# Reordering side work in a fused hash attention and two-stage MLP: token sums, hinge evacuations, and one pair of output weights

## The edit

Four things are moved; no work is added or removed.

1. The token sums for the groups of the first MLP's second batch and of the second MLP's first batch (`sum_ahead`, k = 0, 1, 2) go from the sets 3, 4, 5 of a group to its sets 4, 6, 8, all of them gate sets. In the attention, the first of GpSimd's token sums (`first_sum`) go from steps 4, 7, 10 to 1, 4, 7.
2. In the first hinge set of a group, ScalarE's relu and square of a tile now stand in a row, and the evacuation of the next set's product 0 follows them instead of standing between them.
3. On VectorE, in that same set, `add_hinge(t)` comes before the evacuation of the next set's product 1 instead of after it.
4. One pair of the second output weights is loaded at set 27 instead of 26 and rounded at set 26 instead of 25, and the pair before it is narrowed at set 26 instead of 25.

```diff
+        def wo2_rounded(f):
+            return WO2 + 2 * f + (WO2 + 2 * f == N1 + 1)
+
+        def wo2_split(f):
+
+            return WO2 + 2 * f + 2 + (WO2 + 2 * f + 2 == N1 + 1)
+
+        def wo2_loaded(f):
+            return WO2 + 2 * f + 1 + (WO2 + 2 * f == N1 + 1)
...
-                if WO2 < n <= WO2 + T2 and n % 2 == 0:
-                    f = (n - WO2 - 1) // 2
-                    sp.wait_ge(wo_split, T1 // 2 + f)
-                    load_wo(wo2_v, f)
+                for f in range(T2 // 2):
+                    if n == wo2_loaded(f):
+                        sp.wait_ge(wo_split, T1 // 2 + f)
+                        load_wo(wo2_v, f)
...
-                if i == NP - 3 and u in (4, 7, 10):
-                    first_sum(0 if u == 4 else 2, (u - 7) // 3)
+                if i == NP - 3 and u in (1, 4, 7):
+                    first_sum(0 if u == 4 else 2, u // 7)
...
-                if WO2 + 1 < n <= WO2 + T2 + 1 and n % 2:
-                    f = (n - WO2 - 2) // 2
-                    low_wo(T1 // 2 + f, f, (narrow2(2 * f), narrow2(2 * f + 1)))
+                for f in range(T2 // 2):
+                    if n == wo2_split(f):
+                        low_wo(T1 // 2 + f, f, (narrow2(2 * f), narrow2(2 * f + 1)))
...
-            def hinge_relu(t):
+            def hinge_part(t):
                 act.wait_ge(clamped, t - TILES1 + 1)
                 act.activation(tile(t), tile(t), ACT.Relu, bias=minus_one).then_inc(hinge_parts, 1)
-
-            def hinge_square(t):
                 act.activation(tmp[:, :], tmp[:, :], ACT.Square, bias=half, scale=0.5).then_inc(hinge_parts, 1)
-
-            def hinge_part(t):
-                hinge_relu(t)
-                hinge_square(t)
...
-                if n - 1 not in FIRSTS:
-                    first_product(n)
+                first_product(n)
                 if n in FIRSTS:
                     round_w(n + 1)
                     empty_y(g - 1)
-
-                    hinge_relu(t)
-                    first_product(n + 1)
-                    hinge_square(t)
+                    hinge_part(t)
                     return
...
-                if n < WO2 + T2 and n % 2 and not ahead:
-                    round_wo2(n)
+                for f in range(T2 // 2):
+                    if n == wo2_rounded(f):
+                        round_wo2(f)
...
-                if g < 3 and n - FIRSTS[g] in (3, 4, 5):
-                    sum_x(g + 1, n - FIRSTS[g] - 3)
+                at = (4, 6, 8) if g < 2 else (3, 4, 5) if g == 2 else ()
+                if n - FIRSTS[g] in at:
+                    sum_x(g + 1, at.index(n - FIRSTS[g]))
...
                 empty(n, 4)
-                sum_ahead(n)
                 empty(n, 5)
                 if n - 1 in FIRSTS or n + 1 in FIRSTS:
...
                 empty(n, 6)
+                add_hinge(t)
                 if n in FIRSTS:
                     empty(n + 1, 1)
-                add_hinge(t)
                 clamp(t + 1)
```

More of the change, by code:

```diff
@@ L961, in round_wo, with round_wo2 @@
                 last.then_inc(wo_high, 1)
-            def round_wo2(n):
-                f = (n - WO2) // 2
+            def round_wo2(f):
                 if f < T1 // 2:
@@ L1039, in value_set @@
                     round_wo(f, (narrow(2 * f + 1), narrow(2 * f)))
-                if n >= WO2 and not ahead:
-                    round_wo2(n)
+                for f in range(T2 // 2):
+                    if n == wo2_rounded(f) and not ahead:
+                        round_wo2(f)
                 if ahead:
@@ L1048, in value_set @@
                     round_x(g, 5)
-                    if n >= WO2:
-                        round_wo2(n)
+                    for f in range(T2 // 2):
+                        if n == wo2_rounded(f):
+                            round_wo2(f)
             def hinge_set(n):
```

## The program it belongs to

```python
mask = q_bucket[:, :, :, None] == k_bucket[:, :, None, :]
scores = np.where(mask, scale * q @ k.T, -1e9)
attn_out = softmax(scores) @ v                      # (2, 8, 768, 64) -> x (1536, 512)
gate = 1.0 / (1.0 + np.exp(-(x @ w_gate)))
x = gate * (x @ w_val) @ w_out                      # d_ff 1536
h = x @ w_in                                        # d_ff 2048
g = np.where(h >= 1, h, np.where(h <= -1, 0.0, (h + 1) ** 2 / 4))
out = g @ w_out2
```

## Where the time went without the edit

| what | value |
|---|---|
| measured, median of 3 | 792.55 us |
| profiled execution: its own time, its span | 792.82 us, 790.7 us |
| TensorE matmul busy (PE) | 775.2 us, 98% of the span |
| TensorE weight load busy (PEld) | 717.3 us, 91% |
| VectorE busy (DVE) | 551.3 us, 70% |
| GpSimd busy (POOL) | 538.5 us, 68% |
| ScalarE busy (ACT) | 461.5 us, 58% |
| granted TensorE clock, whole span | 1.00 |
| matmul busy in 0 to 20 us and in 780 to 791 us | 15.83 us of 20, 7.41 us of 11 |
| matmul busy in 20 to 300 us | 275.10 us of 280 |
| matmul busy in 412 to 515 us | 102.88 us of 103 |
| matmul busy in 538 to 550 us, the start of the hinge groups | 10.65 us of 12 |

### Profiler output for the unedited kernel

The page is one execution under the profiler, slowest core; times in us unless marked ns, Lnnn a source line. Parts: engine busy times, 40 slices in busy tenths (PEclk is TensorE's granted clock), DMA queues, the critical chain, the costliest instruction groups (busy, mean ns, idle before and its releaser), DMA issues.

```text
span 790.7 us, 12182 instructions
## 1 busy us (share of the span) xinstructions
PE 775.2 (98%) x4403; PEld 717.3 (91%) x4403; DVE 551.3 (70%) x862; ACT 461.5 (58%) x731; POOL 538.5 (68%) x533
## 2 busy tenths in 40 slices
PE   7999999999999999999999999999999999999998
PEld 6899999998989999999899999988899988899996
DVE  5888888888888666555765655577677776766554
ACT  4888988988997443344453334356455465634443
POOL 4567667778889988877596977747756755465420
PEclk9999999999999999999999999999999999999999
DMA  6895586385100222022021211121121011201002
GB/s 146 181 197 131 136 168 141 79 163 131 55 1 1 80 81 81 29 78 80 27 81 54 80 54 63 44 80 54 32 77 54 29 51 40 95 27 54 1 1 80
DMA packets 61930, 60.08 MB, mean 76 GB/s; under 512 B 28384, under 2 KB 51632, under 8 KB 61872
## 3 DMA queue, kind: packets, MB, share of 16 engines
q1 hardware_dynamic: 61712, 59.32, 28.5%
q10 hardware_dynamic: 160, 0.00, 0.0%
HBM read 37.75 MB, written 3.15 MB: 52 GB/s over the span
## 4 chain that ended last, share of the span: by engine, by line
PE 79%; DVE 6%; ACT 6%; issue 4%; POOL 4%; DMA 0%; SPq 0%; DVEq 0%; POOLq 0%; ACTq 0%
PE ps L748 12%; PE ps L749 11%; PE ps L750 11%; PE ps L777 8%; PE ps L789 5%; PE ps L790 5%; PE ps L788 5%; PE ps L778 4%; PE ps L714 4%; ACT ph L906 2%; PE ps L731 2%; PE ps L732 2%; PE ps L702 2%; DVE probs L1207 2%; PE ps L705 2%
## 5 line engine op out<-in xcount | busy, mean ns | idle before, releaser
L748 PE MATMUL ps<-xop,wset 128*128 128x384 f32 x560 | 191.0, 341 | 4.1 <-DVE u L1282 2.1
L749 PE MATMUL ps<-xop,wset 128*128 128x384 f32 x560 | 189.3, 338 | 0.0
L750 PE MATMUL ps<-xop,wset 128*128 128x384 f32 x560 | 188.8, 337 | 0.0
L1282 DVE TENSOR_TENSOR u<-ps,u 128x384 f32<-128x384 f32 x144 | 79.6, 553 | 109.0 <-PE ps L750 108.3
L516 POOL TENSOR_TENSOR wset<-stage,wset 128x512 fp32r<-128x512 f32 x39 | 56.5, 1448 | 112.7 <-ACT wset L953 112.7
L748 PEld LDWEIGHTS ps<-xop,wset 128*128 128x128 f32 x560 | 105.2, 188 | 18.0 <-issue 3.8
L1218 DVE TENSOR_TENSOR pl<-ps,ph 128x768 fp32r<-128x768 f32 x96 | 91.5, 954 | 26.5 <-ACT ph L906 25.4
L749 PEld LDWEIGHTS ps<-xop,wset 128*128 128x128 f32 x560 | 105.4, 188 | 3.5
L491 POOL TENSOR_SCALAR probs<-probs,small 128x768 f32<-128x768 f32 x96 | 88.4, 927 | 24.9 <-DVE small L1212 22.1
L750 PEld LDWEIGHTS ps<-xop,wset 128*128 128x128 f32 x560 | 105.2, 188 | 0.0
L522 POOL TENSOR_TENSOR wset<-wsum,wset 128x1024 fp32r<-128x1024 f32 x39 | 95.3, 2443 | 0.0
(11 more groups left out here) (134 smaller groups left out, 1710.4 us busy)
## 6 DMA issues: line engine op xcount, KB each, us to landing
stage<-in_moe_w_in_dram SPq DMA_DIRECT2D x16, 512.0 KB, 3.6
stage<-in_moe_w_out_dram SPq DMA_DIRECT2D x14, 512.0 KB, 3.6
stage<-in_moe_w_gate_dram SPq DMA_DIRECT2D x12, 512.0 KB, 4.3
stage<-in_moe_w_val_dram SPq DMA_DIRECT2D x12, 512.0 KB, 3.5
ops<-qh SPq DMA_DIRECT2D x15, 384.0 KB, 5.3
ops<-kh SPq DMA_DIRECT2D x28, 192.0 KB, 5.1
qn<-in_q_dram SPq DMA_DIRECT2D x16, 192.0 KB, 4.5
kn<-in_k_dram SPq DMA_DIRECT2D x16, 192.0 KB, 5.0
```

The source lines that it names most:

```text
L748: pe.matmul(dst, high[:, c, :], high_x(r)[:, c, :], start=(c == 0), stop=False)
L749: pe.matmul(dst, high[:, c, :], low_x(r)[:, c, :], start=False, stop=False)
L750: last = pe.matmul(dst, low[:, c, :], high_x(r)[:, c, :], start=False, stop=(c == 1))
L1282: dve.tensor_tensor(dst, bank(n, r), other, ALU.add).then_inc(e_dve, 1)
```

## Measured

Change in run time: -0.51%.

The change made the kernel faster: 788.58 us, median of 5 runs (787.32 to 789.12), against 792.5 us before (791.66 to 793.6). The ratio is 0.9949, 95% interval [0.9938, 0.996]. The predicted 792.1 us with its range of 790.8 to 793.7 did not hold it. The profiled execution of after took 787.32 us, and its span is 785.2 us.

What follows compares the result with a forecast made beforehand. The prediction took the matmul engine as the bound where the change acts. It summed 792.55 - 0.3 - 0.2 to about 792.1 us, with a range of 790.8 to 793.7.

Steps and rivals of the forecast that it cites:

- The ceiling of 3.9 us: Whole span: products wait for VectorE 2.1 us and 1.8 us, taken as the most reordering could give, apart from the attention.
- new and removed wait nearly cancel: Hinge start: a new wait of some 0.7 us against a shrinking later wait of 0.91 us; net gain 0 to 0.5 us.
- The new wait: Hinge start: product 0 is emptied at about 544.7 instead of 543.65, so the set's third product waits some 0.7 us more.
- The shorter clamp: Hinge start: GpSimd's narrowing of 2.84 us leaves the stretch where a clamp took 1.55 us; may give some 0.4 us back.
- 0.2 us back: VectorE's token sums, up to 2.9 us each: hidden before and after, costing only part of 2.1 us in short waits.
- should be neutral: Attention: moving the shifted sums was expected to neither gain nor lose time.

## Looking back

### Why the prediction was wrong

The prediction had the right bound and the right places, and the wrong sizes. It forecast 0.5 us of gain; 3.9 us were measured, ratio 0.9949.

**The main cause.** The time came from TensorE's late starts, 4.6 us of them in the trace, and over half of that (2.6 us) from VectorE and GpSimd getting out of each other's way, at the first hinge start and behind two value sets. Putting only two narrowing instructions of GpSimd back at their old place in the kernel after lost 1.6 us at the first hinge start (789.71 us against 788.58): beside them VectorE's clamp took 1.55 us instead of 0.56, and relu, square, addition and evacuations are a chain behind it. The new order is needed for that gain as well: moving the pair of weights alone gave 0.96 us there. Moving the token sums alone gained 1.45 us (791.2 us against 792.69), moving GpSimd's sums in the attention 0.91 us, and the new order of relu, square and addition 0.6 us at the second hinge start.

**The ceiling of 3.9 us.** The prediction took the sum of the listed waits of products for VectorE as the most that reordering could give. It was too low as a ceiling: matmul records overlap, 0.34 us long and 0.17 us apart, so each listed wait is about 0.16 us short and small ones are missing. The wait listed as 0.91 us at the hinge start cost 1.07 us; all late starts of 0.1 us and more between 250 and 780 us sum to 7.8 us before, and to 4.3 us over the same matmuls after. It was not what failed in the forecast, since even of the 3.9 us only 0.5 was claimed.

**The hinge start, "new and removed wait nearly cancel": the step that failed.** The new wait, for the late evacuation of product 0, was put at 0.7 us. It is 0.2 us in the kernel after. The prediction worked it out from times at which the clamp still took 1.55 us, though it said itself that the narrowing beside it would leave. Both changes have to be worked out on one timeline. With the order alone the waits did cancel in the first hinge group (1.14 us lost, 1.18 gained); with the pair of weights moved as well, 1.5 us were gained there. The shorter clamp, put at 0.4 us, gave 0.96 us by itself. The prediction had 0 to 0.5 us for the hinge starts, and 2.2 us came.

**The second hinge start was left out of the sum.** Its clamp was 0.56 us before as well (at 668.28), and the new order alone gained 0.6 us there. Both halves of the order are needed: with only ScalarE's (relu and square in a row) the kernel took 792.97 us, with only VectorE's (the addition first) 792.76, against 792.35 before. The addition used to stand behind the evacuation of product 1, which waits for that of product 0, so a square that ends earlier is of no use by itself, and an addition put in front of a late square only waits.

**The token sums, "0.2 us back".** They gave 1.45 us. The prediction read the sums of 2.3 to 2.9 us, and those stood in gate sets already in the kernel before; the ones that cost were shorter, 1.0 to 1.3 us, and stood in value sets. It asked whether the sum itself was hidden, and at two of the three places it was: VectorE even waited for TensorE afterwards. It did not ask what the sum did to GpSimd. The sum held up a weight sum there (1.44 us instead of 0.72), the last weight sum came 0.7 us later, met a gating product that then took 1.09 us instead of 0.55, and the fourth product of the next set, in a row of products with nothing between them, started 0.55 us late. With GpSimd put 0.8 us later by two small instructions, and no token sum there, the same two places lost 0.64 and 0.56 us. At the third place, 455 us, the rows show no such collision, and the sum was not hidden: VectorE had worked without a gap for 5 us, the sum of 1.29 us stood right in front of an evacuation, and the first product of the next set waited for that. This was read from the rows and not tested by itself.

**The attention, "should be neutral".** It gave 0.91 us. The profile before has a wait of 0.76 us of the transposes for GpSimd, once in the whole span, at 185.73 us. GpSimd had worked without a gap from 180.54 to 184.53, and the first instruction in that row was a sum of 1.02 us that the change moves. The prediction called the moved sums neutral without looking at this wait, which stands 5 us behind the start of the last of them.

**What was right.** TensorE is the bound, the changed operations matter only by the product that they delay, and the late evacuation of product 0 does cost something.

### What to carry to other kernels

Where TensorE is busy 98% of the time, compare two traces by the start of each matmul, since busy shares and listed waits can miss half of what is lost (3.9 us listed here, 7.8 us of late starts); the difference shows each cause as a step. When a VectorE or GpSimd instruction on SBUF is moved, look at which instruction of the other engine overlaps it before and after: an instruction that costs nothing itself can shift the other engine into a third one that does. And changes that act on one chain of waits have to be summed on one timeline, with all of them in it.

### What the runs showed of the hardware

An SBUF instruction of VectorE that meets one of GpSimd takes longer by most of what was left of the other: the clamp of 128x768 took 0.56 us free and 1.55 beside a GpSimd subtraction of 1.43 us that began 0.17 us earlier; the gating product of 128x384 took 0.55 us free and 1.09 beside the end of a weight sum; and GpSimd's 128x256 sum took 0.73 us free, 1.10 when the clamp had begun 0.05 us earlier, and 1.44 beside a token sum. The Trainium skill's "SBUF — State Buffer", section "SBUF: two separate sides", calls the loser fully blocked and not slowed in proportion, and these lengths agree: each is longer by 0.13 to 0.27 us less than what was left of the other.

The first 11 us are not the same from one execution to the next. In the trace of before the 46th matmul began at 11.60 us; in the fifteen other traces, all of kernels that are the same up to there, it began between 10.79 and 12.88 us, with the wait listed for the load of `q` between 0.2 and 0.9 us. These 2.1 us are more than any single place of this change gained, and are the likely reason why a part that shows a clear step of 0.9 us in its trace can have an interval that touches 1 in its timing. Once in the fifteen traces such a difference came later, 0.7 us at 36 us, still ahead of everything that was changed. Times behind that point were 775.42 us before and 770.64 and 771.02 us in the two traces of after.
